# A 2D Fourier transform and a SiLU feed-forward: seven slots of 120 rows in the first stage, folds shared by DVE and TensorE, weight transforms placed between

## What was changed

The first stage goes from 4 groups x 8 slots (96 rows, or 120 where the last point sits in extra rows) to 5 groups x 7 slots, 120 rows in all. A later batch has two parts of four and three slots. In the first batch the slots go in groups of 2, 2, 2 and 1; for the first two groups TensorE still does the last fold in its sums, for the other two DVE does it (`corner_x`). Even and odd weight transforms alternate; two stand behind the first group, two behind the last one, four between the first `layer1` units. The middle column's second step becomes one matmul with 48 columns and one that transposes it. The memsets of the odd weights' first row and of padding rows are gone, as that row is now used.

```diff
-GROUPS, SLOTS = 4, 8
-ROWS1 = K1 * GROUPS
-ROWS0 = ROWS1 + K1
+GROUPS, SLOTS = 5, 7
+ROWS = K1 * GROUPS
+N2_ROWS = GROUPS * SLOTS
 XBUF = 4
+PARTS = [(0, 4), (4, SLOTS)]
+FIRST_GROUPS = [(0, 2), (2, 4), (4, 6), (6, 7)]
+FOLDED_BY_PE = 2
+WEIGHTS = [(1, 0), (0, 0), (1, 1), (0, 1), (1, 2), (1, 3), (0, 2), (0, 3)]
+EARLY_WEIGHTS = 4
...
-DFT47_AFTER = [18, 19, 30, 31]
+DFT47_AFTER = [18, 19, 28, 29]
...
-AM_SLOT, UM_FIRST_SLOT, UV_SLOT, UM_SLOT = SLOTS, SLOTS + 1, SLOTS + 2, SLOTS + 4
-FIRST_SLOT = SLOTS + 5
+GROUP_SLOT = [0, 1, 2, 4]
+AM_SLOT, UT_SLOT, UM_SLOT, UV_SLOT = 3, 5, 6, 7
+FIRST_SLOT = 9
...
             load_x(0, 0)
+            load_x(0, 1)
             sp.dma_start(dft47[:, :, :], dft47_t).then_inc(dft47_loaded, 16)
-            for c in range(1, SLOTS):
+            sp.dma_start(fold[:, :, :, :], fold_t).then_inc(fold_loaded, 16)
+            load_win(0)
+            for c in range(2, SLOTS):
                 load_x(0, c)
-            sp.dma_start(fold[:, :, :, :], fold_t).then_inc(fold_loaded, 16)
+            load_win(1)
             sp.dma_start(xm[:, :, :, :], x_mid).then_inc(xm_loaded, 16)
             sp.dma_start(mid47[:, :, :, :], mid47_t).then_inc(mid47_loaded, 16)
-            load_win(0)
-            store_a_first(0)
             sp.dma_start(dft64[:, :, :], dft64_t).then_inc(dft64_loaded, 16)
-            load_win(1)
-            store_a_first(2)
-            load_win(2)
-            store_a_first(4)
-            load_win(3)
-            store_a_first(6)
+            sp.dma_start(ident[:, :], ident_t).then_inc(ident_loaded, 16)
+            for i in range(len(FIRST_GROUPS)):
+                store_a_first(i)
+            store_um()
             load_a(0, 0)
-            sp.wait_ge(mid_row_ready, 4)
-            sp.dma_start(w_mid.rearrange("(a n) -> a n", a=1),
-                         mid_row[:, :, :].rearrange("a q n -> a (q n)")).then_inc(mid_row_stored, 16)
-            sp.wait_ge(mid_row_stored, 16)
-            sp.dma_start(e_mid[:, :], w_mid.rearrange("(f p) -> p f", p=P),
-                         allow_slow_non_contiguous=True).then_inc(e_mid_loaded, 16)
-            store_um(UM_FIRST_SLOT, slice(0, WIDTH[0]))
-            load_wout(0)
+            store_w_mid(0)
             sp.wait_ge(um_stored, 16)
             load_mid(0, 0)
+            load_win(2)
+            load_e_mid(0)
+            load_win(3)
+            load_wout(0)
             load_wout(1)
-            store_um(UM_SLOT, slice(WIDTH[0], COLS))
-            sp.wait_ge(um_stored, 32)
             load_mid(0, 1)
             load_mid(0, 2)
+            store_w_mid(1)
+            load_e_mid(1)
             load_a(0, 1, ring_slot(UV_SLOT + 1))
...
+        def even_odd_x(eng, ops, b, c, n=1):
+            eng.wait_ge(xs_ready, b * SLOTS + c + n)
+            at, to = slice(c % 2, c % 2 + n), slice(c % 4, c % 4 + n)
+            ops.tensor_tensor(xeo[:, to, 0], xs[:, at, 0:2], xs[:, at, 2:4], ALU.add)
+            ops.tensor_tensor(xeo[:, to, 1], xs[:, at, 0:2], xs[:, at, 2:4], ALU.subtract).then_inc(xeo_ready, n)
+        def corner_x(eng, ops, b, c, n=1):
+            eng.wait_ge(xeo_ready, b * SLOTS + c + n)
+            lo, hi = (xeo[:, c % 4:c % 4 + n, :, i, :].rearrange("p i s d -> p s i d") for i in range(2))
+            ops.tensor_tensor(xc[:, 0:2, c:c + n], lo, hi, ALU.add)
+            ops.tensor_tensor(xc[:, 2:4, c:c + n], lo, hi, ALU.subtract).then_inc(xc_ready, n)
...
-            pool.wait_ge(eo_lo_ready, 4)
-            nc.gpsimd.memset(o_hi[0:1, :].bitcast(f32), 0.0).then_inc(o_row_zero, 1)
-            nc.gpsimd.memset(o_lo[0:1, :].bitcast(f32), 0.0).then_inc(o_row_zero, 1)
...
+            def dft47_table(kind, s, part):
+                return dft47[:, kind * 2 + s + 2 * (kind and part)]
             def dft47_part(b, q, half, used):
                 part, kind = q // 2, q % 2
-                n = rows(part * SLOTS // 2)
+                first, end = PARTS[part]
                 pe.wait_ge(freed[half], used)
-                pe.wait_ge(xc_ready, (b - 1) * SLOTS + part * (SLOTS // 2) + SLOTS // 2)
+                pe.wait_ge(xc_ready, b * SLOTS + end)
                 for s in range(2):
-                    at = kind * 2 + s
-                    last = nc.tensor.matmul(ring[0:ROWS1, half, s, :], dft47[0:n, at],
-                                            xc[part][0:n, at].rearrange("p i d -> p (i d)"),
+                    last = nc.tensor.matmul(ring[0:ROWS, half, s, 0:(end - first) * P], dft47_table(kind, s, part),
+                                            xc[:, kind * 2 + s, first:end].rearrange("p i d -> p (i d)"),
                                             start=True, stop=True)
                 last.then_inc(filled, 1)
...
-            def dft47_first(c, half, used):
-                n = rows(c)
-                pe.wait_ge(xeo_ready, c + 1)
-                if used is not None:
+            def dft47_first(i):
+                half, used, _, _ = ring_slot(GROUP_SLOT[i])
+                first, end = FIRST_GROUPS[i]
+                n = (end - first) * P
+                if GROUP_SLOT[i] >= 2:
                     pe.wait_ge(freed[half], used)
+                pe.wait_ge(xeo_ready if i < FOLDED_BY_PE else xc_ready, end)
                 for kind in range(2):
                     for s in range(2):
-                        at = kind * 2 + s
-                        dst = ring[0:ROWS1, half, 0, at * P:at * P + P]
-                        nc.tensor.matmul(dst, dft47[0:n, at], xeo[0:n, c % 2, s, 0], start=True, stop=False)
-                        last = nc.tensor.matmul(dst, dft47[0:n, at + 2 * kind], xeo[0:n, c % 2, s, 1],
-                                                start=False, stop=True)
+                        dst = ring[0:ROWS, half, kind, s * n:s * n + n]
+                        table = dft47_table(kind, s, int(first >= PARTS[1][0]))
+                        if i < FOLDED_BY_PE:
+                            nc.tensor.matmul(dst, table, xeo[:, first:end, s, 0], start=True, stop=False)
+                            last = nc.tensor.matmul(dst, dft47[:, 6 + s] if kind else table, xeo[:, first:end, s, 1],
+                                                    start=False, stop=True)
+                        else:
+                            last = nc.tensor.matmul(dst, table,
+                                                    xc[:, kind * 2 + s, first:end].rearrange("p i d -> p (i d)"),
+                                                    start=True, stop=True)
                 last.then_inc(filled, 1)
...
-            def transform_weights(parity, banks):
-                for q in banks:
-                    pe.wait_ge(win_loaded[q], 16)
-                    if parity == 0:
-                        pe.wait_ge(eo_lo_ready, q + 1)
-                    for k in range(2):
-                        last = nc.tensor.matmul(acc[:, q, :], fold[:, k, parity, :],
-                                                win[:, k, q * 512:q * 512 + 512], start=k == 0, stop=k == 1)
-                    last.then_inc(eo_done, 1)
+            def transform_weights(t):
+                odd, q = WEIGHTS[t]
+                pe.wait_ge(win_loaded[q], 16)
+                if t >= 4:
+                    pe.wait_ge(eo_lo_ready, t - 4 + 1)
+                for k in range(2):
+                    last = nc.tensor.matmul(acc[:, t % 4, :], fold[:, k, odd, :],
+                                            win[:, k, q * 512:q * 512 + 512], start=k == 0, stop=k == 1)
+                last.then_inc(eo_done, 1)
...
-            def dft64_mid(slot, tiles):
-                half, used, _, _ = ring_slot(slot)
+            def dft64_mid():
+                half, used, _, _ = ring_slot(UT_SLOT)
+                am_half, _, am_read, _ = ring_slot(AM_SLOT)
+                pe.wait_ge(dft64_loaded, 16)
                 pe.wait_ge(freed[half], used)
-                for bank, j in enumerate(tiles):
-                    for i in range(PAIRS):
-                        at, n = pair_columns(j, i)
-                        last = nc.tensor.matmul(ring[0:BATCH, half, bank, at:at + n], am[:, :, j * PAIRS + i],
-                                                dft64[:, 0, P - n:P], start=True, stop=True)
-                last.then_inc(filled, 1)
+                pe.wait_ge(freed[am_half], am_read)
+                nc.tensor.matmul(ring[:, half, 0, 0:BATCH * K1 // 2], dft64[:, 0, :],
+                                 am[:, :, :].rearrange("p b k -> p (b k)"), start=True, stop=True).then_inc(filled, 1)
...
+            def turn_mid():
+                half, used, _, _ = ring_slot(UM_SLOT)
+                ut_half, _, ut_read, _ = ring_slot(UT_SLOT)
+                pe.wait_ge(ident_loaded, 16)
+                pe.wait_ge(freed[half], used)
+                pe.wait_ge(freed[ut_half], ut_read)
+                nc.tensor.matmul(ring[0:BATCH * K1 // 2, half, 0, 0:P], ut[:, :], ident[:, :],
```

(143 more changed lines are left out.)

145 lines of the change are left out of this document (66 added, 79 removed).

## The program it belongs to

```python
def _attn_ref(x):                      # x: 4 x 3008 x 256
    X = np.fft.fft(x, axis=1)
    X = np.fft.fft(X, axis=2)
    return X.real.astype(np.float32)

def _moe_ref(x, w_in, w_out):          # x: 12032 x 256, w_in: 256 x 2048, w_out: 2048 x 256
    h = x @ w_in
    g = h * (1.0 / (1.0 + np.exp(-h)))
    return (g @ w_out).astype(np.float32)
```

## The kernel as it stood

| | before |
|---|---|
| time, median of 3 | 867.55 us (867.49 to 868.56) |
| profiled execution | 867.98 us, span 866.2 us |
| TensorE busy | 854.1 us (99%), 3912 matmul records |
| weight loads busy | 704.5 us |
| DVE / ScalarE / GpSimd busy | 435.1 / 435.4 / 558.1 us |
| TensorE's waits, 0 to 60 us | 6.5 us before its first matmul (at 6.53 us), then 0.8, 0.5 and 0.3 us |
| pace of 128-column matmuls in `dft47_first` | 0.43 us each up to 11.5 us, 0.22 us each after |
| last copy of `a_first` (ScalarE) | 23.32 us, 0.59 us long |
| last record of that head stage; start of the first `layer1` | 22.90 us; 39.80 us |
| DVE busy, 33 to 50 us | 10.79 us |
| chain that ended last | PE 96%, DVE 2%, issue 1% |

### One profiled run, no edit

The page is one execution under the profiler, slowest core; times in us unless marked ns, Lnnn a source line. Parts: engine busy times, 40 slices in busy tenths (PEclk is TensorE's granted clock), DMA queues, the critical chain, the costliest instruction groups (busy, mean ns, idle before and its releaser), DMA issues.

```text
span 866.2 us, 11289 instructions
## 1 busy us (share of the span) xinstructions
PE 854.1 (99%) x3912; PEld 704.5 (81%) x3912; DVE 435.1 (50%) x660; ACT 435.4 (50%) x474; POOL 558.1 (64%) x321
## 2 busy tenths in 40 slices
PE   6999999999999999999999999999999999999998
PEld 6578878778888888878888887877888888888886
DVE  5375445455555455445545554545545545455552
ACT  2474554554554554555545446455455445545543
POOL 1169978845566996956555897875555555566563
PEclk9999999999999999999999999999999999999999
DMA  9651120030015103012005212003000101000101
GB/s 272 209 143 55 37 89 6 1 121 25 1 51 131 37 19 93 1 50 73 25 0 140 61 37 81 14 0 121 26 1 26 60 0 45 2 1 11 39 1 49
DMA packets 27410, 46.66 MB, mean 54 GB/s; under 512 B 4900, under 2 KB 15880, under 8 KB 27364
## 3 DMA queue, kind: packets, MB, share of 16 engines
q1 hardware_dynamic: 27365, 46.01, 17.7%
HBM read 27.34 MB, written 18.66 MB: 53 GB/s over the span
## 4 chain that ended last, share of the span: by engine, by line
PE 96%; DVE 2%; issue 1%; DMA 0%; ACT 0%; DVEq 0%; ACTq 0%
PE acc L485 20%; PE acc L491 20%; PE acc L487 20%; PE ring L454 10%; PE ring L455 10%; PE ring L456 10%; PE ring L416 2%; PE ring L449 2%; PE acc L505 1%; PE ring L431 1%; PE ring L432 1%; DMA xin<-x_dev 0%; PE ring L531 0%; DVE wo_lo L693 0%; DVE base L708 0%
## 5 line engine op out<-in xcount | busy, mean ns | idle before, releaser
L360 POOL TENSOR_TENSOR g_lo<-g,g_hi 128x1024 fp32r<-128x1024 f32 (+1 forms) x192 | 454.4, 2367 | 271.9 <-ACT g_hi L610 271.8
L608 ACT ACTIVATE g<-h 128x1024 f32<-128x1024 f32 (+1 forms) x192 | 200.5, 1044 | 384.9 <-DVE h L713 384.7
L708 DVE SCALAR_TENSOR_TENSOR base<-u_mid,e_mid,ring 128x512 f32<-128x512 f32 (+1 forms) x192 | 141.3, 736 | 321.2 <-PE ring L456 321.2
L491 PE MATMUL acc<-g_lo,wo_hi 128*128 128x512 f32 (+1 forms) x768 | 297.2, 387 | 0.0
L485 PE MATMUL acc<-g_hi,wo_hi 128*128 128x512 f32 (+1 forms) x768 | 297.1, 387 | 0.0
L487 PE MATMUL acc<-g_hi,wo_lo 128*128 128x512 f32 (+1 forms) x768 | 297.0, 387 | 0.0
L610 ACT ACTIVATE g_hi<-h 128x1024 fp32r<-128x1024 f32 (+1 forms) x192 | 197.1, 1027 | 0.0
L491 PEld LDWEIGHTS acc<-g_lo,wo_hi 128*128 128x128 f32 x768 | 144.5, 188 | 28.2
L485 PEld LDWEIGHTS acc<-g_hi,wo_hi 128*128 128x128 f32 x768 | 144.7, 188 | 27.8
L487 PEld LDWEIGHTS acc<-g_hi,wo_lo 128*128 128x128 f32 x768 | 144.3, 188 | 27.8
L712 DVE TENSOR_TENSOR h<-base,ring 128x512 f32<-128x512 f32 (+1 forms) x192 | 130.0, 677 | 19.4
(11 more groups left out here) (50 smaller groups left out, 471.8 us busy)
## 6 DMA issues: line engine op xcount, KB each, us to landing
xin<-x_dev SPq DMA_DIRECT2D x28, 384.0 KB, 5.0
out_t<-out_sb SPq DMA_DIRECT2D x32, 256.0 KB, 2.2
a_in<-a_scr SPq DMA_DIRECT2D x48, 128.0 KB, 2.3
a_scr<-a_out SPq DMA_DIRECT2D x12, 384.0 KB, 3.0
out_t<-out_sb SPq DMA_DIRECT2D x16, 241.0 KB, 3.6
win<-w_in SPq DMA_DIRECT2D x4, 512.0 KB, 5.9
wout<-w_out SPq DMA_DIRECT2D x2, 1024.0 KB, 6.9
u_mid<-mid_rows SPq DMA_DIRECT2D x8, 256.0 KB, 3.9
```

The source lines that it names most:

```text
L360: nc.gpsimd.tensor_tensor(g_lo[r % LAG][:, :, 0:WIDTH[j]], g[:, r % 2, :, 0:WIDTH[j]], g_hi[r % LAG][:, :, 0:WIDTH[j]].bitcast(f32), ALU.s ...
L491: last = nc.tensor.matmul(acc[:, a, 0:WIDTH[j]], wo_hi[:, f, w], g_lo[r % LAG][:, s, 0:WIDTH[j]], start=False, stop=f == FB - 1)
L608: nc.scalar.activation(g[:, r % 2, :, 0:WIDTH[j]], h[:, r % 2, :, 0:WIDTH[j]], ACT.Silu)
L708: nc.vector.scalar_tensor_tensor(base[:, r % 2, w], u_mid[j][:, :], e_mid[:, f:f + 1], ring[:, half, 0, w], ALU.mult, ALU.add).then_inc(ba ...
```

## Timing with the edit

The kernel now needs 0.77% more time.

The kernel after took 873.19 us (median of 7, 872.68 to 879.05) against 867.75 us (867.43 to 868.80): a ratio of 1.0077, 95% interval 1.0053 to 1.0101. The prediction said 866.5 us, at most 869.5. The profiled execution took 872.68 us, span 870.8 us; TensorE was busy for 849.1 us of it, 5.0 us less than before, and waited for 9.6 us more.

A forecast was written before the change was run, and what follows sets the result against it. TensorE, busy 99% of the span, was taken to bound the kernel. From 867.5 us, 2.6 came off in later batches and 1.6 was added in the head (1.2 later end, 0.4 DVE): 866.5 us, range 863.5 to 869.5.

The forecast's parts named there:

- the loop: Later batches: two jobs in each of three batches have 384 columns instead of 512, and the six give back 2.6 us.
- the dates up to a_in: Head: TensorE starts 2.3 us later, the last group's copy is at 26 us, and a_in is ready 8.2 us after it, at 34.2.
- the bare round and split: Head, after a_in: the next round and split, 1.3 us, stand bare where the middle column's 1.9 us fill them before.
- the wait of "some 5 us": Head: TensorE runs dry near 29.3 us and waits some 5 us for a_in, where other weight transforms fill the time before.
- The first `layer1`: Head: layer 1 starts near 37.5 us, not 39.9, with two more transforms (3.5 us) behind it.
- the first `layer2`: End of the head: 1.2 us later than before, with two more transforms (3.5 us) behind layer 1's start.
- the strongest way to slower: Head: TensorE's 5 us wait halves its clock, tile and first units run so for some 5 us; 869.5 us.
- DVE, where the weight splits already crowd, may add 0.4: Head: DVE, with weight splits keeping it busy 10.8 us in 33 to 50 us, may add 0.4 us.

## Afterwards

### Why the prediction was wrong

The kernel took 873.2 us where 866.5 was forecast, outside the range of 863.5 to 869.5. The main cause is the order of work on DVE and ScalarE in the head: three of the four splits of `w_out` stand between the third and the fourth unit there, TensorE waits 3.2 us behind them, and then its clock halves. With the `w_out` work alone moved ahead of the units the kernel took 869.3 us. The second cause is TensorE's 4.4 us wait for a_in, the transformed data coming back from DRAM, which also halves the clock. With both dealt with (two more weight transforms in that wait and the `w_out` work ahead) it took 865.3 us, against 867.75 for the kernel before.

- **Right: the loop.** The forecast was that six shorter jobs give back 2.6 us. The loop became 2.4 us shorter, and with 512 columns put back in those jobs it was 2.5 us longer again.
- **Right: the dates up to a_in.** TensorE was to start at 8.8 us (8.80), to run dry near 29.3 us (30.0), and a_in was to be there at 34.2 us (34.4); the bare round and split of 1.3 us measured 1.4 us. Some luck is in them: the first matmul waited last for its table, not for the folds, which ended at 8.57 us, and in other executions x came up to 1.8 us later, and all that hangs on it.
- **Wrong size: the wait of "some 5 us".** It was 4.4 us, but it was priced as a wait alone. The granted clock was 0.56 in the 3.6 us behind it, and the tile took 3.53 us; with spare matmuls in the wait it took 2.05 us. The first `layer1` started at 39.4 us, not 37.5, and the first `layer2` 3.0 us later than before where 1.2 was forecast. The half pace had been named as the strongest way to slower, with 869.5 us, but was left out of the sum, when the likeliest case had a 5 us idle stretch in it and the trace of the kernel before showed half pace behind the one such stretch that it has, at the start.
- **The step that failed: "DVE, where the weight splits already crowd, may add 0.4".** From the first `layer2` to the first product of the next batch's first stage, in the loop, the kernel needs 4.6 us more than before, by the profile. Of that, 2.1 us are waits of TensorE around the second tile of the 64-point step (3.24 us, against 0.33 and 0.82 before), and 2.4 us are half pace from 62 to 68.2 us (by so much the stretch from that tile on is longer, with the waits taken out). The forecast counted DVE's busy time in a window and not the order. Each engine works in the order of its program, and the second tile waits for the fourth unit's `h` to free its half of PSUM. Between the first unit's `h` and that one the change put four splits of transformed weights instead of two, and it moved a `w_out` split from between the first units to behind the third: from there to the fourth unit DVE needs 6.5 us instead of 2.9. Of these, 1.4 us is DVE waiting for ScalarE's rounding, and 1.2 us a collision: two splits took 3.59 us beside GpSimd's subtraction and 2.36 us without it. The Trainium skill's page "SBUF — State Buffer" ("SBUF: two separate sides") says that the port pair that DVE and GpSimd share is "an exclusive lock, not a bandwidth split", for DVE instructions with two SBUF inputs too. These splits have two, and the traces agree: in two other orders of the `w_out` work a single split that started during GpSimd's work took 2.45 and 3.37 us, and each ended 1.1 us behind GpSimd's, about the 1.2 us that a split takes by itself.
- **What was not the cause.** The two transforms between the first groups fill time of which part is open anyway: with them behind all groups the last group started 0.6 us earlier (2.2 us, against an execution in which x came as late), TensorE waited 2.8 us between the groups, and the kernel took 872.1 us. And the late start of the units is harmless by itself: with the `w_out` work ahead they started 2.8 us later still, and the wait before the second tile was gone.

Part of the spread stays open: the kernel after had times from 872.7 to 879.1 us with mean granted clocks from 0.996 to 0.989, the kernel before 867.4 to 868.8. Longer times went with lower clocks, and x came at dates up to 1.8 us apart, but only one execution of each kernel has a trace.

### What to carry to other kernels

When a change takes work out of a prologue, list for each engine in program order what stands ahead of the instruction that frees the next buffer; a busy share of a window does not show it. Price a wait of TensorE of a few microseconds with and without half pace behind it (here 1.5 us and 2.4 us more, behind 4.4 and 3.2 us), and move real work into it. Before an edit is blamed for a shift of a date, look how far that date moves in kernels that leave the stretch alone. Put DVE instructions that read two SBUF operands where GpSimd rests.

### What was not expected of the hardware

Two DVE instructions more or fewer ahead of a loop can be worth 5 us in it. With two `w_out` splits taken from DVE and given to GpSimd, the loop became 4.9 us longer (629.7 to 634.6 us), with DVE's waits at the turn of the loop put down to no semaphore (waits of DVE: total us, times, longest):

```profile
DVE h L756 <- issue: 6.8, 2, 4.1
DVE base L752 <- issue: 5.2, 2, 2.6
```

In that kernel 20 packets went through one of the instruction queues, 10 in the kernel after. The other kernel that gave two splits to GpSimd had 20 too, with the same waits; all others had 10, and the kernel before 11.

```profile
q14 instruction: 20, 0.16, 0.1%
```

Two kernels tested whether it is the number of instructions ahead of the loop. The first put two empty ones there:

```diff
+            dve.nop()
+            dve.nop()
```

> The kernel with the w_out splits shared by DVE and GpSimd (876.2 us), with two empty DVE instructions ahead of the loop in place of the two splits that DVE lost. Theory G (where DVE's loop code lies decides whether it is there when the loop turns): DVE's two waits of 2.5 and 4.1 us at the turn of the loop vanish, TensorE loses nothing between 100 and 800 us (3.3 us before), and the time falls to about 873 us. Rival H (GpSimd's extra work or the transfers make them): they stay, 876 us.

It took 876.49 us; the waits stayed (5.8 and 5.3 us in two each), and the packets (21). The second put two real ones there, on a tile that nothing reads:

```diff
+            nc.vector.memset(fill[:, 0:1], 0.0)
+            nc.vector.memset(fill[:, 1:2], 0.0)
```

> The kernel with w_out splits shared with GpSimd (876.2 us) and two real one-element DVE instructions ahead of the loop. If the place of DVE's code in the loop makes the two waits of 2.5 and 4 us at its turn, they vanish or change here, unlike with the two empty ones (5.3 and 5.8 us in all, TensorE 2.5 us): 873 us. If they stay, it is GpSimd's changed code or something else: 876 us.

It took 869.42 us (868.05 to 870.38): DVE has no such wait, the loop is 629.6 us, and the queue shows 10 packets again. So two instructions more on DVE made the kernel 6.8 us faster; in the profiles 5 us of that is the loop. GpSimd's work and the transfers are the same with and without the two instructions, so they alone are not the cause. That it is the fetch of DVE's code is what the packets suggest and is not shown; why two empty instructions do not do it was not tried.
